# Block products on the two PSUM banks in turn, high parts of the feature tiles copied by ScalarE, and sums first in VectorE's program

**Profiler page.** The page is one execution under the profiler, slowest core; times in us unless marked ns, Lnnn a source line. Parts: engine busy times, 40 slices in busy tenths (PEclk is TensorE's granted clock), DMA queues, the critical chain, the costliest instruction groups (busy, mean ns, idle before and its releaser), DMA issues. The chain is left out here.

```text
span 776.7 us, 13138 instructions
## 1 busy us (share of the span) xinstructions
PE 751.6 (97%) x4370; PEld 681.4 (88%) x4370; DVE 614.6 (79%) x906; ACT 466.3 (60%) x921; POOL 545.5 (70%) x488
## 2 busy tenths in 40 slices
PE   8999999999999699999999999999899999999998
PEld 7999999899888598989989899998788898898997
DVE  5889989989986778898778888877878876666763
ACT  4788888788786666756576666654424335333333
POOL 6446758877948969687768878766967866776640
PEclk9999999999999999999999999999999999999999
DMA  7577677778651311121211222122112113311202
GB/s 200 127 172 182 149 190 172 159 188 192 153 139 45 115 55 55 57 94 54 69 54 55 93 59 68 55 64 87 54 55 68 55 61 127 107 60 55 68 28 82
DMA packets 43475, 76.19 MB, mean 98 GB/s; under 512 B 8560, under 2 KB 14928, under 8 KB 43408
## 3 DMA queue, kind: packets, MB, share of 16 engines
q1 hardware_dynamic: 43264, 75.05, 35.6%
q10 hardware_dynamic: 144, 0.30, 0.1%
HBM read 47.64 MB, written 4.67 MB: 67 GB/s over the span
## 5 line engine op out<-in xcount | busy, mean ns | idle before, releaser
L645 POOL TENSOR_TENSOR a_lo<-w_in_raw,a_hi 128x512 fp32r<-128x512 f32 x96 | 131.7, 1386 | 70.8 <-ACT a_hi L892 69.8
L1312 PE MATMUL s_ps<-b_hi,a_hi 128*128 128x384 f32 x448 | 152.8, 341 | 11.9 <-DVE u L1093 10.8
L1313 PE MATMUL s_ps<-b_lo,a_hi 128*128 128x384 f32 x448 | 152.1, 340 | 0.0
L1314 PE MATMUL s_ps<-b_hi,a_lo 128*128 128x384 f32 x448 | 151.5, 338 | 0.0
L1136 DVE TENSOR_TENSOR hid_lo<-hid,hid_hi 128x384 fp32r<-128x384 f32 x128 | 132.1, 1032 | 4.4
L651 POOL TENSOR_TENSOR w_out_lo<-w_out_raw,w_out_hi 128x512 fp32r<-128x512 f32 x64 | 91.6, 1432 | 60.2 <-ACT w_out_hi L899 60.1
L1037 DVE TENSOR_TENSOR p_lo<-pt_ps,p_hi 128x512 fp32r<-128x512 f32 x144 | 98.1, 686 | 20.6 <-ACT p_hi L798 17.5
L798 ACT ACTIVATE p_hi<-pt_ps 128x512 fp32r<-128x512 f32 x144 | 85.7, 596 | 31.7 <-PE pt_ps L1261 31.7
L1312 PEld LDWEIGHTS s_ps<-b_hi,a_hi 128*128 128x128 f32 x448 | 84.6, 189 | 20.3 <-issue 16.0
L1031 DVE TENSOR_REDUCE neg_max<-s_ps 128x1 f32<-128x768 f32 x96 | 91.2, 950 | 3.7 <-PE s_ps L1249 2.2
L789 ACT ACTIVATE probs<-s_ps,neg_max 128x768 f32<-128x768 f32 x96 | 86.2, 898 | 5.6 <-DVE neg_max L1031 4.6
(11 more groups left out here) (191 smaller groups left out, 1817.3 us busy)
## 6 DMA issues: line engine op xcount, KB each, us to landing
w_in_raw<-in_w_in SPq DMA_DIRECT2D x64, 256.0 KB, 3.2
w_out_raw<-in_w_out SPq DMA_DIRECT2D x64, 256.0 KB, 2.6
qk_raw<-in_qk SPq DMA_DIRECT2D x16, 384.0 KB, 3.6
v_raw<-in_v SPq DMA_DIRECT2D x16, 192.0 KB, 4.0
kb<-qk_lo SPq DMA_DIRECT2D x16, 192.0 KB, 2.9
inv_all<-inv_dram SPq DMA_DIRECT2D x16, 192.0 KB, 3.8
o_low<-o_sb SPq DMA_DIRECT2D x16, 192.0 KB, 3.2
out_y<-y_out SPq DMA_DIRECT2D x12, 256.0 KB, 2.7
```

What stands on the lines that cost most here:

```text
L645: pool.tensor_tensor(lo[:, 2 * part:2 * part + 2], raw[:, part % 2], hi[:, 2 * part:2 * part + 2].bitcast(f32), ALU.subtract).then_inc(a_r ...
L1312: pe.matmul(dst, a_h[:, a, d], b_h[:, b, d], start=opens and d == 0, stop=False, skip_group_check=True)
L1313: pe.matmul(dst, a_h[:, a, d], b_l[:, b, d], start=False, stop=False, skip_group_check=True)
L1314: last = pe.matmul(dst, a_l[:, a, d], b_h[:, b, d], start=False, stop=d == 1, skip_group_check=True)
```

**Old kernel.**

- time, median of 3 runs: 777.29 us
- the profiled execution: time / span: 778.5 us / 776.7 us
- TensorE matmul busy: 751.6 us (97%)
- VectorE busy: 614.6 us (79%)
- ScalarE busy: 466.3 us (60%)
- GpSimd busy: 545.5 us (70%)
- mean granted TensorE clock: 0.993

**Reference program.**

```python
def _attn_ref(q, k, v, centroids):          # B 2, H 8, S 768, D 64
    # rows and keys are assigned to the nearest of 16 centroids by cosine
    mask = q_assign[:, :, :, None] == k_assign[:, :, None, :]
    scores = np.where(mask, scale * np.matmul(q, k.transpose(0, 1, 3, 2)), -1000000000.0)
    ...
    return np.matmul(attn, v)

def _moe_ref(x, w_in, w_out):               # x 1536 x 512, w_in 512 x 2048, w_out 2048 x 512
    h = x @ w_in
    g = np.maximum(h, 0.0) + np.log1p(np.exp(-np.abs(h)))
    return g @ w_out

def _moe2_ref(x, w_in, w_out):
    h = x @ w_in
    g = h * np.clip(h + 3.0, 0.0, 6.0) / 6.0
    return g @ w_out

def reference(**kwargs):
    attn_out = _attn_ref(**attn_kwargs)
    x = attn_out.transpose(0, 2, 1, 3).reshape(B * S, H * D)
    return _moe2_ref(_moe_ref(x, **moe_kwargs), **moe2_kwargs)
```

**Modification.** The order of the block products becomes 0, 1, 2, 3, 5, 4, 6 of the old list, so that they fall on banks 0, 1, 0, 1, 0, 1, 0. The sum c22 is then done ahead of c12, and tile 1 is c22 and tile 2 is c12. VectorE's `hidden` is split in three: the value stays on VectorE (`hid_value`), the high part is copied by ScalarE (`hid_high`), the low part stays on VectorE (`hid_low`) at a later place of its program. The first half of a step's units of the second product reads tiles 0 and 2, and the second half tiles 1 and 3, in place of 0, 1 and 2, 3. The units of the second product are distributed otherwise between the block products, in step 1 otherwise than in the rest. In step 0 the copy x1 and the sum u2 are issued earlier, and the last attention products stand at other places between the block products.

```diff
--- before.py
+++ after.py
@@ -53,7 +53,7 @@
 A_PARTS = 4
 
 
-PRODUCTS = ((0, 0, 1, True), (4, 5, 3, True), (1, 4, 1, False), (2, 2, 2, True), (5, 1, 3, False), (6, 3, 4, True), (3, 6, 2, False))
+PRODUCTS = ((0, 0, 1, True), (4, 5, 3, True), (1, 4, 1, False), (2, 2, 2, True), (6, 3, 4, True), (5, 1, 3, False), (3, 6, 2, False))
 
 
 def build(nc, qk, v, centroids, w_in1, w_out1, w_in2, w_out2, out):
@@ -296,7 +296,7 @@
 
 
         N_PRODUCTS, N_SUMS, N_TILES = 7, 5, 4
-        U2, U4, C12, C22, C21 = 1, 2, 3, 4, 5
+        U2, U4, C22, C12, C21 = 1, 2, 3, 4, 5
 
         N_B_SUMS = 4
 
@@ -306,7 +306,7 @@
 
         def tile_source(k, m):
 
-            return (bank(k, 0), c12[:, :], u4[:, :], u2[:, k % 2])[m]
+            return (bank(k, 0), u4[:, :], c12[:, :], u2[:, k % 2])[m]
 
         def hid_cols(m):
 
@@ -807,6 +807,13 @@
                     act.wait_ge(odd_moved, 32 * (n // 2))
                 act.activation(o_sb[:, o_slot(n), h * HALF:(h + 1) * HALF], o_ps[:, 0:HALF], ACT.Copy).then_inc(o_copied, 1)
 
+            def x1_copy(k):
+
+                act.wait_ge(products, N_PRODUCTS * k + 1)
+                if k:
+                    act.wait_ge(sums_done, N_SUMS * (k - 1) + U2)
+                act.activation(x1[:, :], bank(k, 0), ACT.Copy).then_inc(x1_copied, 1)
+
             act.wait_ge(consts, 5)
             split_high(0)
             act.wait_ge(qk_hi_ready[0], 1)
@@ -838,23 +845,18 @@
                     if q == 1 and n:
                         o_copy(n - 1, 1)
                     high(n, u + 1)
+                    if g + 2 == TILES:
+                        x1_copy(0)
                     if g + 2 < TILES:
                         exps(g + 2)
                     high(n, u + 2)
 
-            def x1_copy(k):
-
-                act.wait_ge(products, N_PRODUCTS * k + 1)
-                if k:
-                    act.wait_ge(sums_done, N_SUMS * (k - 1) + U2)
-                act.activation(x1[:, :], bank(k, 0), ACT.Copy).then_inc(x1_copied, 1)
-
             def tile_wait(k, m):
 
                 if m == 0:
                     act.wait_ge(products, N_PRODUCTS * k + 3)
                 else:
-                    act.wait_ge(sums_done, N_SUMS * k + (0, C12, C22, C21)[m])
+                    act.wait_ge(sums_done, N_SUMS * k + (0, C22, C12, C21)[m])
                 if k:
                     act.wait_ge(hid_lo_ready, N_TILES * (k - 1) + m + 1)
 
@@ -878,6 +880,14 @@
                     softplus(k, m)
                 else:
                     relu_plus3(k, m)
+
+            def hid_high(k, m):
+
+                q = 2 * k + m % 2
+                act.wait_ge(hid_ready, N_TILES * k + m + 1)
+                if q >= 3:
+                    act.wait_ge(second_done, q - 2)
+                act.activation(hid_hi[:, q % 3, hid_cols(m)], hid[:, m], ACT.Copy).then_inc(hid_hi_ready, 1)
 
             def a_high(k, part):
 
@@ -936,10 +946,12 @@
                     y_wide(e - 1, 3)
                 if step == 1 and e == 3:
                     output(2, NT - 1)
-                x1_copy(k)
+                if k:
+                    x1_copy(k)
                 if k + 1 < LAST_STEP:
                     a_high(k + 1, 0)
                 if k:
+                    hid_high(k - 1, 3)
                     w_out_high(2 * k)
                 tile(k, 0)
                 if k == 0:
@@ -947,13 +959,16 @@
                 if k + 1 < LAST_STEP:
                     for part in (1, 2, 3):
                         a_high(k + 1, part)
+                hid_high(k, 0)
                 if e + 1 < BLOCKS and 1 <= step <= 6:
                     for i in ((0,), (1,), (2,), (3, 4), (5,), (6,))[step - 1]:
                         b_high(e + 1, i)
                 tile(k, 1)
                 tile(k, 2)
+                hid_high(k, 1)
                 if k:
                     w_out_high(2 * k + 1)
+                hid_high(k, 2)
                 if step == 0 and e in (1, 2):
                     for o in range(DT - 1):
                         y_wide(e - 1, o)
@@ -961,6 +976,7 @@
                     for m in range(NT - 1):
                         output(2, m)
             tile(LAST_STEP - 1, 3)
+            hid_high(LAST_STEP - 1, 3)
             for m in range(NT):
                 output(3, m)
 
@@ -1045,6 +1061,14 @@
                 if n:
                     dve.wait_ge(inv_out, 16 * n)
                 dve.reciprocal(inv[:, :], row_sum[:, n % 2]).then_inc(inv_ready, 1)
+
+            def u2_sum(k):
+
+                dve.wait_ge(products, N_PRODUCTS * k + 2)
+                dve.wait_ge(x1_copied, k + 1)
+                if k >= 2:
+                    dve.wait_ge(hid_ready, N_TILES * (k - 1))
+                dve.tensor_tensor(u2[:, k % 2], x1[:, :], bank(k, 1), ALU.add).then_inc(sums_done, 1)
 
             dve.wait_ge(cent_tr, 2)
             dve.wait_ge(halves_ready, 4)
@@ -1082,58 +1106,50 @@
                             k_rows(n + 2)
                         row_max(g + 3)
                     low(n, u + 2)
+            u2_sum(0)
             inverses(NH - 1)
-
-            def u2_sum(k):
-
-                dve.wait_ge(products, N_PRODUCTS * k + 2)
-                dve.wait_ge(x1_copied, k + 1)
-                if k >= 2:
-                    dve.wait_ge(hid_ready, N_TILES * (k - 1))
-                dve.tensor_tensor(u2[:, k % 2], x1[:, :], bank(k, 1), ALU.add).then_inc(sums_done, 1)
 
             def u4_sum(k):
 
                 dve.wait_ge(products, N_PRODUCTS * k + 4)
                 dve.wait_ge(sums_done, N_SUMS * k + U2)
                 if k:
-                    dve.wait_ge(hid_ready, N_TILES * (k - 1) + 3)
+                    dve.wait_ge(hid_ready, N_TILES * (k - 1) + 2)
                 dve.tensor_tensor(u4[:, :], u2[:, k % 2], bank(k, 1), ALU.add).then_inc(sums_done, 1)
 
-            def c12_sum(k):
+            def c22_sum(k):
 
                 dve.wait_ge(products, N_PRODUCTS * k + 5)
-                if k:
-                    dve.wait_ge(hid_ready, N_TILES * (k - 1) + 2)
-                dve.tensor_tensor(c12[:, :], u2[:, k % 2], bank(k, 1), ALU.add).then_inc(sums_done, 1)
-
-            def c22_sum(k):
-
-                dve.wait_ge(products, N_PRODUCTS * k + 6)
                 dve.wait_ge(sums_done, N_SUMS * k + U4)
                 dve.tensor_tensor(u4[:, :], u4[:, :], bank(k, 0), ALU.add).then_inc(sums_done, 1)
 
+            def c12_sum(k):
+
+                dve.wait_ge(products, N_PRODUCTS * k + 6)
+                if k:
+                    dve.wait_ge(hid_ready, N_TILES * (k - 1) + 3)
+                dve.tensor_tensor(c12[:, :], u2[:, k % 2], bank(k, 1), ALU.add).then_inc(sums_done, 1)
+
             def c21_sum(k):
 
                 dve.wait_ge(products, N_PRODUCTS * k + 7)
-                dve.wait_ge(sums_done, N_SUMS * k + C22)
+                dve.wait_ge(sums_done, N_SUMS * k + C12)
                 dve.tensor_tensor(u2[:, k % 2], u2[:, k % 2], bank(k, 0), ALU.add).then_inc(sums_done, 1)
 
-            def hidden(k, m):
-
-                q, at = 2 * k + m // 2, N_TILES * k + m + 1
-                hi, lo = hid_hi[:, q % 3, hid_cols(m)], hid_lo[:, q % 3, hid_cols(m)]
-                dve.wait_ge(act_ready, at)
+            def hid_value(k, m):
+
+                dve.wait_ge(act_ready, N_TILES * k + m + 1)
                 if k < 2 * STEPS:
                     dve.scalar_tensor_tensor(hid[:, m], tile_source(k, m), 0.0, hid[:, m], ALU.max, ALU.add).then_inc(hid_ready, 1)
                 else:
                     dve.scalar_tensor_tensor(hid[:, m], hid[:, m], 6.0, tile_source(k, m), ALU.min, ALU.mult).then_inc(hid_ready, 1)
-                dve.wait_ge(hid_ready, at)
-                if q >= 3:
-                    dve.wait_ge(second_done, q - 2)
-                dve.tensor_copy(hi, hid[:, m]).then_inc(hid_hi_ready, 1)
-                dve.wait_ge(hid_hi_ready, at)
-                dve.tensor_tensor(lo, hid[:, m], hi.bitcast(f32), ALU.subtract).then_inc(hid_lo_ready, 1)
+
+            def hid_low(k, m):
+
+                q = 2 * k + m % 2
+                dve.wait_ge(hid_hi_ready, N_TILES * k + m + 1)
+                dve.tensor_tensor(hid_lo[:, q % 3, hid_cols(m)], hid[:, m], hid_hi[:, q % 3, hid_cols(m)].bitcast(f32),
+                                  ALU.subtract).then_inc(hid_lo_ready, 1)
 
             def b_low(e, i):
 
@@ -1152,23 +1168,29 @@
             for k in range(LAST_STEP):
                 e, step = k // STEPS, k % STEPS
                 if k:
-                    hidden(k - 1, 3)
+                    hid_value(k - 1, 3)
                 if step == 1 and e in (1, 2):
                     y_rest(e - 1, 1)
-                u2_sum(k)
+                if k:
+                    u2_sum(k)
+                    hid_low(k - 1, 3)
                 if e + 1 < BLOCKS and step >= 2:
                     for i in ((0,), (1,), (2,), (3, 4), (5,), (6,))[step - 2]:
                         b_low(e + 1, i)
+                hid_value(k, 0)
                 u4_sum(k)
```

(33 more changed lines are left out.)

**Predicted.** The prediction took TensorE as the limit in the feed-forward part. Near 6 us of later u waits, 1 us of clock and 3 us at the start sum to 10 us; it took 7, giving 770.3 us, range 765 to 777.

**Effect.** The edit saved 2.2% of the run time.

| | before | after |
|---|---|---|
| time, median | 777.17 us (4 runs, 776.3 to 778.11) | 760.02 us (4 runs, 759.69 to 761.24) |
| ratio | | 0.9782, 95% interval 0.9765 to 0.9799 |
| profiled execution: time / span | 778.5 / 776.7 us | 759.92 / 758.2 us |
| TensorE busy | 751.6 us | 746.8 us |
| VectorE busy | 614.6 us | 521.6 us |

The account below looks back on a forecast made before the run.

Parts of the forecast that it names:

- TensorE is the limit and only its idle time and clock can be won: Feed-forward part: TensorE is the limit, 90 matmuls a step take about 15.5 us; idle time and lost clock are about 18 us.
- The later waits for u give near 6 us, with 1 us of clock: TensorE's waits for the first sum u after the start: most go, near 6 us, with 1 us of clock.
- The start gives 3 of 9 us: Start of the feed-forward part: only three products cover step 1's chain of sum, softplus, copy, sum; 3 of 9 us won.
- New waits take 3 of the sum of 10: Whole kernel: the gains sum to 10 us, of which 7 is taken, since new waits appear.
- The slack of 0.6 to 1.5 us at the first unit holds: First unit of a step needs hid_lo of tile 2, just behind two subtractions of 0.98 us; slack counted as 0.6 to 1.5 us.
- The strong way to a slower kernel: First unit's slack is missing: 0.5 us wait in each of 31 steps, 785 us; slower by over 0.2% had chance 0.11.

**Why the change gave more than twice what was forecast.**

The forecast was 770.3 us, in a range from 765 to 777. The measured time is 760.02 us against 777.17. The direction and the place were right and the sum was not. In the two profiled spans (776.7 and 758.2 us) the change won 18.5 us where 7 were forecast. Of the 11.5 us between, 7.1 lie in steps 2 to 30, 0.6 in steps 0 and 1, 1.8 in new waits that did not come, and 2.0 in attention, which the forecast did not count. Steps, products and tiles are counted from 0.

**The main cause.** In steps 2 to 30 of the feed-forward part TensorE stopped for VectorE's sums, and after the change it does not stop at all: these 29 steps went from 471.0 to 456.9 us, 14.1 of the 18.5 us. Product 3 of a step reads no sum, but it writes the bank that the sum u2 reads and must wait for it. At the long stops of the kernel before, the sum that TensorE waited for (u2) stood in VectorE's program behind the split of a feature tile, while its inputs were there. One stop of step 3, on VectorE before:

```profile
298.70 1.33 DVE L1134 CAST hid_hi<-hid 128x384 fp32r<-128x384 f32 x1
300.06 0.97 DVE L1136 TENSOR_TENSOR hid_lo<-hid,hid_hi 128x384 fp32r<-128x384 f32 x1
300.95 0.54 DVE L1093 TENSOR_TENSOR u<-x,s_ps 128x384 f32<-128x384 f32 x1
```

TensorE before, in the same place:

```profile
299.08 0.34 PE L1312 MATMUL s_ps<-b_hi,a_hi 128*128 128x384 f32 x1
...
301.64 0.41 PE L1312 MATMUL s_ps<-b_hi,a_hi 128*128 128x384 f32 x1 [1.86 <-DVE u L1093]
```

In the kernel after, VectorE does the sum at once and the subtraction behind it, and the high copy is ScalarE's:

```profile
292.18 0.54 DVE L1071 TENSOR_TENSOR u<-x,s_ps 128x384 f32<-128x384 f32 x1
292.85 0.98 DVE L1151 TENSOR_TENSOR hid_lo<-hid,hid_hi 128x384 fp32r<-128x384 f32 x1
```

From step 2 on u2 was ready 0.14 to 1.17 us before its product started in the kernel before, and is ready 1.9 to 3.8 us before it in the kernel after. Two parts make this margin: the sum first, and more units of the second product ahead of product 3. With these two alone TensorE had no wait for u2 from step 2 on, and u2 was ready at least 0.9 us ahead. With the sum put back behind the subtraction in the changed kernel the margin fell to between 0.14 and 2.1 us, and steps 2 to 30 took 457.2 us, only 0.3 more. The other two parts act elsewhere: the copies on ScalarE bring the splits in time, and the banks in turn give time to the later sum, as the next paragraphs show.

**No part that was tried does this alone.** With the sum first as the only change the kernel took 769.45 us, with the new places of the units only 772.58, and with both 773.63. Both together were slower than the sum alone mainly in steps 0 and 1 (3.3 of 4.2 us). With the copies on ScalarE as the only change it was slower, 785.75 us: VectorE still waited for every copy in its old place, 88.8 us in all. The changed kernel with the casts back on VectorE took 783.48 us, since the splits, which now stand behind the sums, then come too late for the first unit: its waits for hid_lo are 10.6 us in seven of the steps 2 to 30. The changed plan (sums first, splits late) needs the cast off VectorE, and the cast off VectorE needs a program in which VectorE does not wait for the copy in the old place.

**The banks in turn** give the second sum (u4) its time: one more product and its units now lie between product 3, which u4 reads, and the next product that writes the same bank. With nearly all of the change but the old order of products the kernel took 768.39 us, and most steps of the second layer were 0.27 us longer.

**Step by step through the prediction:**

- *TensorE is the limit and only its idle time and clock can be won*: right. A step without a stop takes 15.7 to 15.8 us, near the 15.5 that was counted from 90 matmuls.
- *The later waits for u give near 6 us, with 1 us of clock*: this is the step that failed, by size. Steps 2 to 30 gave 14.1 us and not 7. The list of waits held 8.5 us for u from step 2 on, and 1.0 us for another tile that the forecast did not count. The clock behind the stop at 563 us cost about 1.5 us: the forecast read it from a window that began at 565 us, but it was at 0.50 from 564 on.

```profile
564.00:566.00 2.00, 2.00 (x7) 0.50 0.09 35
566.00:568.00 2.00, 2.00 (x8) 0.73 0.03 8
```

Of the last 3 us, 1.7 is what such a list leaves out at ten stops. Its idle time begins at the modelled end of the last matmul, 0.34 us after its start, while the next can start after 0.17, as these two of the kernel after did:

```profile
292.99 0.34 PE L1334 MATMUL s_ps<-b_hi,a_hi 128*128 128x384 f32 x1
293.17 0.34 PE L1335 MATMUL s_ps<-b_lo,a_hi 128*128 128x384 f32 x1
```

Short stops are not listed at all. The 0.27 us a step that the old order of the products costs in the second layer is such a stop.
- *The start gives 3 of 9 us*: 3.6 us, right in its size, and in part by luck. The stops listed in steps 0 and 1 fell from 7.9 us (1.1, 4.6 and 2.3) to 3.7 (0.2, 1.7 and 1.8), but the clock lost there rose from 1.7 us to near 2.7 (an estimate from the windows of the kernel after, counted from the product that starts at 255.45 us), and the forecast had no term for it:

```profile
254.00:256.00 2.00, 0.55 (x2) 0.53 0.68 253
256.00:258.00 2.00, 2.00 (x7) 0.50 0.00 0
258.00:260.00 2.00, 1.89 (x7) 0.50 0.00 0
260.00:262.00 2.00, 2.00 (x8) 0.76 0.00 0
```

With the sum behind the subtraction again step 1 became 2.4 us longer.
- *New waits take 3 of the sum of 10*: outside the start only the end got longer, by 1.16 us: with no block products left to cover it, the first unit of the last step waits 0.9 us for hid_lo of tile 2, which VectorE now writes behind its last sum.
- *The slack of 0.6 to 1.5 us at the first unit holds*: the trace shows 0.2 to 1.6 us in steps 2 to 30, so it held there, but because of the copies on ScalarE. The strong way to a slower kernel, slack that isn't there (785 us), is what the kernel with the casts on VectorE shows. That its 783.48 us are so near is luck: the forecast had 0.5 us in each step, and there the waits lay in few steps (2.66 us in steps 3 and 11, 2.86 in step 19) and cost clock too.
- *Attention was not in the sum*: it was 1.96 us shorter in the traces (step 0 started at 240.48 and 238.52 us). Without the four extra matmuls near its start the changed kernel took the same, 760.13 us, and kernels with the old attention code showed the same spread, so this part is not an effect shown.

**Why 83 us off VectorE weigh so much.** The cast is not 0.65 us of fixed work. In the kernel before its 128 instances have this spread (min, median, max in ns):

```profile
L1134 DVE CAST hid_hi<-hid x128: 359/361/1890, 249.6 to 767.3; 128x384 fp32r<-128x384 f32 x128
```

On ScalarE, after:

```profile
L890 ACT ACTIVATE hid_hi<-hid x128: 506/512/564, 249.8 to 747.1; 128x384 fp32r<-128x384 f32 x128
```

At 499.21 us the cast took 1.21 us while GpSimd was busy from 498.89 to 501.55, and at 504.83 us, with GpSimd idle, 0.36. This holds for all: the 55 casts with no GpSimd instruction beside them took 359 to 363 ns, and the 73 with one took 359 to 1890. Of the subtractions the 40 without one took 557 to 560 ns, and the 88 with one 557 to 2081. The median is worse on ScalarE, but a step that has no slack pays for the long ones. The sums, which read one operand from PSUM, took 0.54 to 0.56 us throughout. The Trainium skill (GPSIMD Engine Reference, Specifications) says that GpSimd's SBUF interfaces are shared with VectorE and contended by VectorE instructions in a two-port mode or with two SBUF inputs; the trace agrees, with 0.36 us against up to 1.89 for the cast and 0.56 against up to 2.08 for the subtraction of two SBUF tiles. No run here took GpSimd's work away. That GpSimd causes the long instances is read from where they lie, and no experiment shows it.

**What stays open.** No kernel has all of the change but the new places of the units, so their share in the changed kernel is known only from the kernels with them. No kernel split the 3.6 us of steps 0 and 1 any further than to the 2.4 us of the sum's place. The new order of the products was tried only together with the sums and tiles that follow from it.

**What to carry to other kernels.**

Where one engine is the limit and others feed it through sums, look at how long before its use each input is ready, not at how busy the feeder is: what another engine waits for goes first, what is only needed later goes behind it, and a part is moved to another engine only where the first does not then wait for it in the same place. A part of such a plan can be harmful alone, as the copies were here (785.75 us), and two parts together can give no more than one. Count a gain by start-to-start lengths of the repeated step against the shortest of its kind, since a list of waits leaves out the overlap at every stop, the short stops and the clock behind a long one.

**What the runs showed of the hardware.**

- A stop of TensorE of 2.66 us was followed by 2 us at a granted clock of 0.50 (1.2 GHz) and 2 us at a mean of 0.69, after it had been at 2.4 GHz and busy up to the stop; stops of 1.86 and 1.37 us in the kernel before showed 1.00 behind them. In step 1 of the changed kernel, where TensorE was busy for only 2.5 of the 6 us from 250 to 256, the clock was 0.53, 0.50, 0.50 and 0.76 in the windows from 254 to 262 us. The Trainium skill (TensorE: Matmul & The Clock Gate, Part 1) says that the clock is gated by the recent activity of the array, between these two levels; the windows agree.
- Attention, the same code in six kernels, ended up to 2.6 us apart (step 0 started between 238.29 and 240.88 us). The three latest had a granted clock of 0.88, 0.88 and 0.83 between 10 and 20 us, and the three earliest 1.00.
- ScalarE's copy of 128x384 stayed within 506 and 564 ns in all 128 instances, VectorE's cast of the same tile ranged from 359 to 1890, and from 359 to 363 in the 55 instances with no GpSimd instruction beside them.
